# Attention and a split-precision feed-forward on one core: one stage after the other, or token block by token block

**Profile.** How to read it: one execution, slowest core, us unless ns; L and a number is a source line. 1 busy time by engine, 2 the same in 40 slices (tenths; PEclk the granted TensorE clock), 3 DMA queues, 4 the chain that set the end, 5 groups by cost and what they waited for, 6 DMA issues and landing times.

```text
span 843.7 us, 10450 instructions
## 1 busy us (share of the span) xinstructions
PE 780.1 (92%) x3636; PEld 645.7 (77%) x3636; DVE 411.5 (49%) x624; ACT 290.2 (34%) x487; POOL 339.6 (40%) x275
## 2 busy tenths in 40 slices
PE   1489887899889999999999999999999999999998
PEld 0288776788878787788888888888888888788886
DVE  4998999997435765746553212212122122121222
ACT  5676566754244435345532111111111111111110
POOL 2665655572157333580005154262462452520210
PEclk9976778775789999999999999999999999999999
DMA  3213211320041111130001020120110101000111
GB/s 102 64 60 103 75 59 59 92 88 20 1 152 51 50 50 50 50 102 12 0 0 51 1 62 24 38 63 14 50 43 27 56 26 37 12 13 0 50 35 52
DMA packets 22627, 39.94 MB, mean 47 GB/s; under 512 B 2880, under 2 KB 10688, under 8 KB 22592
## 3 DMA queue, kind: packets, MB, share of 16 engines
q1 hardware_dynamic: 20768, 33.20, 12.9%
q0 software_dynamic: 1824, 6.29, 2.3%
HBM read 37.10 MB, written 2.36 MB: 47 GB/s over the span
## 4 chain that ended last, share of the span: by engine, by line
PE 66%; issue 2%; DVE 2%; POOL 1%; DMA 0%; DVEq 0%; POOLq 0%
PE o_bank L911 11%; PE h_bank L911 11%; PE o_bank L913 11%; PE o_bank L912 11%; PE h_bank L913 11%; PE h_bank L912 11%; POOL wh L137 0%; DVE gl L845 0%; DVE acc L859 0%; DMA dpe<-dp 0%; DVE gf L839 0%; DVE sp L833 0%; DVE yo L863 0%; POOL wl L140 0%; DVE yo L903 0%
## 5 line engine op out<-in xcount | busy, mean ns | idle before, releaser
L888 DVE SCALAR_TENSOR_TENSOR gl<-h_bank,gh 128x512 fp32r<-128x512 f32 x96 | 66.4, 691 | 295.0 <-ACT gh L811 295.0
L911 PE MATMUL h_bank<-xh,wl 128*128 (+1 forms) x432 | 171.9, 398 | 3.6 <-DVE ones L823 3.5
L911 PE MATMUL o_bank<-gh,wl 128*128 128x512 f32 x432 | 170.0, 394 | 3.9 <-DVE gl L845 3.9
L811 ACT ACTIVATE gh<-h_bank 128x512 fp32r<-128x512 f32 x96 | 57.4, 598 | 337.4 <-PE h_bank L913 337.4
L913 PE MATMUL h_bank<-xh,wh 128*128 (+1 forms) x432 | 171.2, 396 | 0.0
L912 PE MATMUL h_bank<-xl,wh 128*128 (+1 forms) x432 | 170.3, 394 | 0.0
L913 PE MATMUL o_bank<-gh,wh 128*128 128x512 f32 x432 | 168.9, 391 | 0.0
L912 PE MATMUL o_bank<-gl,wh 128*128 128x512 f32 x432 | 168.8, 391 | 0.0
L140 POOL TENSOR_TENSOR wl<-stg,wh 128x512 f32 (+1 forms) x72 | 98.3, 1366 | 9.6 <-POOL wh L137 7.6
L911 PEld LDWEIGHTS o_bank<-gh,wl 128*128 128x128 f32 x432 | 81.1, 188 | 23.7 <-DVE gl L845 5.6
L911 PEld LDWEIGHTS h_bank<-xh,wl 128*128 128x128 f32 x432 | 81.7, 189 | 22.7 <-issue 3.9
(11 more groups left out here) (101 smaller groups left out, 965.9 us busy)
## 6 DMA issues: line engine op xcount, KB each, us to landing
stg<-weights SPq DMA_DIRECT2D x72, 256.0 KB, 2.6
dpe<-dp POOLq DMA_DIRECT2D x15, 256.0 KB, 3.6
t_ar<-re_rows SPq DMA_DIRECT2D x12, 192.0 KB, 2.4
t_ai<-im_rows SPq DMA_DIRECT2D x12, 192.0 KB, 2.5
t_q<-q_rows SPq DMA_DIRECT2D x12, 192.0 KB, 3.7
t_k<-k_rows SPq DMA_DIRECT2D x12, 192.0 KB, 3.8
t_v<-v_rows SPq DMA_DIRECT2D x12, 192.0 KB, 2.6
yo<-dp POOLq DMA_DIRECT2D x3, 768.0 KB, 4.8
```

Of the source, the lines that this page charges most:

```text
L811: act.activation(gh[:, f % NH, :], h_bank[f % NH][:], ACT.Relu).then_inc(g_hi, 1)
L888: dve.scalar_tensor_tensor(gl[:, f % NH, :], h_bank[f % NH][:], 0.0, gh[:, f % NH, :].bitcast(F32), ALU.max, ALU.subtract).then_inc(g_read ...
L911: pe.matmul(dst, wt_l, in_h, start=start, stop=False)
```

**Starting point.**

| | before |
|---|---|
| device time, median of three | 848.58 us |
| span of the profiled execution | 843.7 us |
| TensorE matmul, busy | 780.1 us, 92% |
| VectorE, busy | 411.5 us, 49% |
| ScalarE, busy | 290.2 us, 34% |
| GpSimd, busy | 339.6 us, 40% |
| first h_bank matmul starts at | 233.75 us |
| GpSimd, t_q scaled (128x384), mean of one | 1364 ns |
| GpSimd, t_k scaled (128x384), mean of one | 1209 ns |
| GpSimd, one multiplication into kp (128x384), mean of one | 1206 ns |
| GpSimd, wl of a 128x512 piece in the feed-forward, mean of one | 1330 ns |

**Computes.**

```python
def _attn_ref(q, k, v, a_re, a_im):            # B, H, S, D = 2, 8, 768, 48
    mag = np.sqrt(a_re * a_re + a_im * a_im)
    scale = np.minimum(mag, 0.999) / (mag + 1e-06)
    a_re_n, a_im_n = (a_re * scale, a_im * scale)
    for t in range(S):
        new_re = ar * S_re - ai * S_im         # ar, ai: a_re_n, a_im_n at t, by row of the state
        new_im = ar * S_im + ai * S_re
        S_re, S_im = (new_re + outer(k_t, v_t), new_im)
        y[:, :, t] = q_t @ S_re

def _moe_ref(x, w_in, w_out):                  # x: 1536 x 384, w_in: 384 x 2048
    h = x @ w_in
    g = np.maximum(h, 0.0) + np.log1p(np.exp(-np.abs(h)))
    return g @ w_out

def _moe2_ref(x, domain_probs, w1, w2):        # w1: 4 x 384 x 1024
    p = domain_probs / (domain_probs.sum(-1, keepdims=True) + 1e-09)
    for e in range(4):
        out += p[:, e:e + 1] * (np.maximum(x @ w1[e], 0.0) @ w2[e])
```

**Modification.** The feed-forward goes block by block: for one block of 512 tokens all 48 tiles (16 softplus, 32 relu) run, then the next block. Four chunks of attention come ahead of the first tile. The eight others are placed in fixed steps among the tiles of the block before theirs. Weights are loaded and split again for each block, tile by tile, into a ring of six; ScalarE makes the high part. There are two h_banks in place of four, LAG is 2 in place of 3, and b_x serves the sums, both transposes, the scores and the outputs of a placed chunk. The state is added up in PSUM, and outputs come out with tokens as columns, without a transpose after them. The inner operations of the attention are partly merged. A separate path for very strong decays is still there and doesn't run with these inputs.

```diff
-LAG = 3
+N1 = NS1 * NF
+PER_TB = NST * NF
+TILES = NTB * PER_TB
+LAG = 2
+AHEAD = 3
+RING = 6
+NSTG = 4
+NG = 3
+SPACING = 8
+LEAD = 12
...
+        def steps_at(n):
+            bases = [(c, PER_TB * (c // CPB - 1) + LEAD + SPACING * (c % CPB)) for c in range(CPB, CHUNKS)]
+            return [(c, n - b) for c, b in bases]
...
+            # ScalarE
+                for n in range(TILES):
+                    tb, i, _ = place(n)
+                    if i < N1:
+                        exp_of(n)
+                        if i:
+                            high_of(n - 1)
+                        if i == N1 - 1:
+                            high_of(n)
+                            second_input(tb)
+                    else:
+                        act.wait_ge(h_ready, n + 1)
+                        wait_sem(act, o_done, n - NG + 1)
+                        act.activation(gh[:, n % NG], h_bank[n % 2][:], ACT.Relu).then_inc(g_hi, 1)
+                    if n + AHEAD < TILES:
+                        split_high(n + AHEAD)
...
+                    for c, s in steps_at(n):
+                        if s == -1:
+                            squares(c)
+                        if s == 0:
+                            inverse_root(c)
+                            log_eps(c)
+                        if s == 2:
+                            inverse(c)
+                        if s == 4:
+                            act.preload_act_table_set("trig_and_small")
+                            half_angle(c)
+                        if s == 5:
+                            to_round(c)
+                        if s == 6:
+                            sine_cosine(c)
+                            act.preload_act_table_set("natural_log_exp_and_others")
+                            grow_shrink(c)
+                        if s == 8:
+                            evict_k(c)
+                        if s == 9:
+                            evict_q(c)
+                        if s == 11:
+                            high_rows(c)
+                            keep_state(c)
...
+            # GpSimd
+                def scale_rows(c):
+                    landed(pool, "q", c)
+                    wait(pool, "grow", c + 1)
+                    pool.tensor_tensor(t_q[:, c % 2], t_q[:, c % 2], grow[:], ALU.mult).then_inc(done["q_e"], 1)
+                    landed(pool, "k", c)
+                    wait(pool, "shrink", c + 1)
+                    pool.tensor_tensor(t_k[:, c % 2], t_k[:, c % 2], shrink[:], ALU.mult).then_inc(done["k_e"], 1)
+                def keys(c):
...
+                    pool.tensor_tensor(kp[:, c % 2], pairs(t_k[:, c % 2]), turned(c), ALU.mult
+                                       ).then_inc(done["k_p"], 1)
+                def split_low(n):
+                    pool.wait_ge(w_hi, n + 1)
+                    pool.tensor_tensor(wl[:, n % RING], stg[:, n % NSTG], wh[:, n % RING].bitcast(F32), ALU.subtract
+                                       ).then_inc(w_lo, 1)
...
+                for n in range(TILES):
+                    if n + AHEAD < TILES:
+                        split_low(n + AHEAD)
...
+                    for c, s in steps_at(n):
+                        if s == 7:
+                            scale_rows(c)
+                            keys(c)
...
+            # VectorE
+                def minus_abs(n):
+                    dve.wait_ge(h_ready, n + 1)
+                    wait_sem(dve, h_free, softplus_at(n) - 1)
+                    dve.tensor_scalar(sp[:, n % 2].bitcast(U32), h_bank[n % 2][:].bitcast(U32), 0x80000000, None,
+                                      ALU.bitwise_or).then_inc(e_in, 1)
+                def add_relu(n):
+                    dve.wait_ge(e_log, softplus_at(n) + 1)
+                    wait_sem(dve, g_ready, n - 1)
+                    dve.scalar_tensor_tensor(gf[:, n % 2], h_bank[n % 2][:], 0.0, sp[:, n % 2], ALU.max, ALU.add
+                                             ).then_inc(h_free, 1)
+                def low_of(n):
+                    dve.wait_ge(g_hi, n + 1)
+                    dve.wait_ge(h_free, softplus_at(n) + 1)
+                    dve.tensor_tensor(gl[:, n % NG], gf[:, n % 2], gh[:, n % NG].bitcast(F32), ALU.subtract
+                                      ).then_inc(g_ready, 1)
...
+                for n in range(TILES):
+                    tb, i, _ = place(n)
+                    if i < N1:
+                        minus_abs(n)
+                        if i:
+                            add_relu(n - 1)
+                        if i > 1:
+                            low_of(n - 2)
...
+                        if i == N1 - 1:
+                            add_relu(n)
+                            low_of(n - 1)
+                            low_of(n)
+                            second_input(tb)
+                    else:
+                        relu_low(n)
+                        if i >= N1 + NF and i % NF == LAG - 1:
+                            end_expert(tb, (i - N1) // NF - 1)
+                    for c, s in steps_at(n):
+                        if s == 0:
+                            power(c)
+                        if s == 1:
+                            magnitude(c)
+                            log_step(c)
+                        if s == 3:
+                            tangent(c)
+                            negative(c)
+                        if s == 4:
+                            angle(c)
+                            rows(c)
+                        if s == 5:
+                            fraction(c)
+                        if s == 7:
+                            keep_row(c)
+                            queries(c)
+                        if s == 10:
+                            causal(c)
+                        if s == 11:
+                            low_rows(c)
...
+            # TensorE
+                def first_product(n):
+                    tb, i, group = place(n)
+                    pe.wait_ge(w_lo, n + 1)
...
+                    if n >= 2 and (n - 2) % PER_TB < N1:
+                        pe.wait_ge(h_free, softplus_at(n - 2) + 1)
+                    else:
+                        wait_sem(pe, g_ready, n - 1)
...
+                    mm.then_inc(h_ready, 1)
+                def second_product(n):
+                    group = place(n)[2]
+                    pe.wait_ge(g_ready, n + 1)
...
+                for n in range(TILES):
+                    tb, i, _ = place(n)
+                    first_product(n)
+                    for c, s in steps_at(n):
+                        if s == 5:
+                            add_up(c)
+                        if s == 8:
+                            turn_k(c)
+                        if s == 9:
+                            turn_q(c)
+                        if s == 10:
+                            score(c)
+                        if s == 11:
+                            attend(c)
+                            add_state(c)
+                    if n >= LAG and i not in (N1, N1 + 1):
+                        second_product(n - LAG)
+                    if i == N1 - 1:
+                        second_product(n - 1)
+                        second_product(n)
```

More of the change, by code:

```diff
@@ L12 @@
+import math
 from contextlib import ExitStack
@@ L122, in heads @@
[L122 to L132, removed]
@@ L147, in build @@
[L147 to L153, removed]
+        fast = ExitStack()
@@ L164, in pipeline, with wait_sem @@
[L164 to L174, removed]
-        with ExitStack() as ps:
-            bank = [ps.enter_context(nc.psum_tensor(f"bank{i}", [P, 512], F32)) for i in range(8)]
-            b_l, b_p, b_tr, b_y, b_st = bank[0], bank[1], bank[2:6], bank[6], bank[7]
+        def wait_sem(eng, s, count):
+            if count > 0:
+                eng.wait_ge(s, count)
@@ new lines, in landed, with starts_batch, ends_batch, rows_to @@
+        def landed(eng, name, c):
+            eng.wait_ge(done[f"ld_{name}{c % 2}"], 16 * (c // 2) + 16)
+        def starts_batch(c):
+            return c % CB == 0
+        def ends_batch(c):
+            return c % CB == CB - 1
+        def rows_to(c):
+            return c - c // CB
+        def kept_to(c):
+            return sum(not ends_batch(i) for i in range(c + 1))
+        def carries(c):
+            return c >= CPB - 1 and not ends_batch(c)
+        def carried_to(c):
+            return sum(carries(i) for i in range(c + 1))
@@ new lines, in _ @@
+                for n in range(NSTG):
+                    load_weights(n)
+                load_rows(2)
+                load_rows(3)
+                load_values(2)
+                load_values(3)
+                load_weights(NSTG)
+                load_weights(NSTG + 1)
+                for n in range(TILES):
+                    tb, i, _ = place(n)
+                    if n + NSTG + LAG < TILES:
+                        load_weights(n + NSTG + LAG)
+                    for c, s in steps_at(n):
+                        if s == -4:
```

(255 more changed lines are left out.)

1268 lines of the change are left out of this document (675 added, 593 removed).

**After the run.** The edit cost 17.1% of the run time.

The changed kernel takes 993.50 us, the median of four runs (991.97 to 996.08), against 848.96 us for the kernel before (four runs, 848.23 to 852.95). The ratio is 1.171, with a 95% interval of 1.166 to 1.176. The profiled execution took 993.61 us, and its span is 991.4 us, 147.7 us more than before.

What follows compares the result with a forecast made beforehand. The feed-forward's two products were taken to bound the kernel where they run. 88 + 597 + 58 + 105 + 40 + 10 = 898 us, less overlap, 885 us of span and 890 us; predicted 888 us, range 850 to 932.

Steps and rivals of the forecast that it cites:

- each of the three costs named as added to TensorE's path: On TensorE: eight other chunks' matmuls +58 us, softplus waits for the low part +105 us, placed chunks' chains +40 us.
- The feed-forward's own 597 us: Feed-forward's two products on TensorE: 2592 matmuls at 0.230 us each take 597 us, kept by the change.
- the way past 930 us: Whole kernel: waits that lower TensorE's granted clock would take the time past 930 us.
- The start: Ahead of the feed-forward: only four chunks remain, so the first product comes at about 88 us, 146 us earlier.
- The wait for the low part: Softplus tiles: second product waits for VectorE's low part behind minus_abs, 2.5 us in 14 tiles of three blocks, +105 us.
- The attention's matmuls: Eight placed chunks on TensorE: 84 matmuls a chunk, about 0.1 us each at full clock, about +58 us.
- a reduction "for narrow ones": Placed attention matmuls: 84 a chunk make 8 us, less for narrow ones; no separate size given.
- The chains of the placed chunks: Eight placed chunks: chains, such as GpSimd's before turn_k, don't fit between their steps; 5 us a chunk, +40 us.
- Less some overlap of the waits: Sum of terms: 898 us less some overlap of the waits, say 885 us of span.
- Block changes and the end: The three block changes and the kernel's end add 10 us.
- The way to a faster kernel that was named: Chunk chains mostly hidden, attention matmuls falling into softplus waits: 835 us; a faster kernel was given chance 0.10.

**Why the prediction missed the time.**

The change was forecast slower, at 888 us with a range of 850 to 932; it took 993.5 us. The direction held, and each of the three costs named as added to TensorE's path was found there. But the sum missed by 105 us, and the largest part of the miss is a term said to stay as it was: the feed-forward's own matmuls.

**The main cause.** The earlier start of the feed-forward saved 139.0 us, and two things cost more than that. The first is the eight chunks placed among the tiles: with them left out, the kernel took 831.4 us, 162 us less by the medians and 170 us less between the two profiled executions (821.1 us in place of 991.4). Of the 170 us, 84.2 are their matmuls on TensorE and 55.4 are waits for chains that don't fit between their steps. Most of the rest are feed-forward matmuls that take 28.8 us longer in all, about 20 of it at half clock. The second is the softplus tiles' low part: TensorE waits 94.5 us in 42 waits, as VectorE writes it behind an operation that needs TensorE's newest product. With VectorE's low_of ahead of minus_abs alone the kernel took 907.0 us, 86.5 us less.

**The feed-forward's own 597 us, said to be kept:** this is the step that failed, and the largest single miss. Its matmuls took 646.7 us, 50 us more. The forecast took over the rate of a dense stretch at a granted clock of 1.00, while its other terms put gaps of 2 us and more into 42 tiles and longer ones at the chunks. After the first h_bank matmul the clock is at half for 119 us (5.8 us in the kernel before). It costs 43 us on all matmuls, 35 of them here. The gaps' effect on the clock was named in one sentence as the way past 930 us, and not counted. Another 10 us are the ends of the matmuls ahead of the 62 waits, about 0.16 us each, and 5 us were there before the change, when these matmuls took 601.7 us and not 597.

That the gaps bring the half clock is shown for 30 softplus tiles: with eight matmuls that nothing needs put into each of their gaps, half clock in them went from 30.7 us to 0 and their time from 206.7 to 193.4 us, with 240 matmuls more. The remaining 88 us of half clock, 51 of them in the relu tiles with chunks, had no such test; in the kernel with nothing placed, the same relu tiles had none. The Trainium skill, "TensorE: Matmul & The Clock Gate", section "Part 1: The HAM clock gate", says that a hardware block sets the clock "based on how busy the PE has been recently". The trace agrees: the granted clock was 0.90 in ten of these tiles and 1.00 with their gaps filled.

**The start, forecast at about 88 us:** 94.7 us. The four first chunks follow at 12.0 us each, where they took 15.4 us before. In the six other kernels measured, whose start is the same, it came at 94.4 to 99.0 us, so the term was 6 to 11 us low.

**The wait for the low part, forecast at +105 us (2.5 us in each of 42 tiles):** 94.5 us in 42 waits. A plain one is 1.98 us in the profile. Counted as the forecast did, from when the next matmul could have started, it is 2.14 us; the low part took 0.68 us and not the 1.06 us of the row used. Those in tiles with a chunk's magnitudes are up to 6.7 us and weren't foreseen, so part of the closeness is two errors that offset each other. That a distance of three hid it before holds too: with LAG 3 put back the waits for the low part were 4.7 us. The time then came to 929.8 us and not lower, as 61 us of other waits grew to 103 us; a likely cause, not tested by itself, is that the weight ring's slots come free later.

**The attention's matmuls, forecast at +58 us:** 84.2 us. There are 684, as forecast within 12; at full clock they start every 0.111 us, which is 76 us. The 0.1 us of the estimate was somewhat low, and a reduction "for narrow ones", which had no row behind it, was worth little: in the changed kernel only 96 of the 684 have 48 columns, at 0.08 us each, as the outputs now come with 128 columns. The other 8 us are matmuls at half clock.

**The chains of the placed chunks, forecast at +40 us:** 55.4 us, 34.8 at turn_k and 20.6 at add_up. At turn_k the cause is as described: GpSimd scales two tiles and multiplies 768 columns (1.00, 1.00 and 2.35 us) and TensorE stands up to 4.8 us. At add_up the profile names no releaser for most of the time. With the turns one tile later, and the chunks started one tile earlier, the kernel took 955.0 us, 38.5 us less, and both waits were halved.

**"Less some overlap of the waits":** the terms had summed to 898 us of span, and 13 us were taken off with no row behind it. Nothing overlapped. The attention's matmuls could have filled the softplus waits only if they were issued there, and by the placement none is: counted from 0, a chunk's first matmul comes in tile 17 of a block at the earliest, and the last softplus tile is tile 15. So the terms stand one behind another on TensorE, and the two edits (low_of first, turns later) saved 86.5 and 38.5 us singly and 125.5 us together.

**Block changes and the end, forecast at +10 us:** about 16 us, 9.6 after the last matmul (3.9 before) and 6.0 at first products. Against the 885 us of span forecast, the misses add up: start 7, feed-forward matmuls 50, attention matmuls 26, low part -10, chains 15, block changes and end 6, overlap 13, together 106 us (991.4 - 885). The forecast's own sum gives 890 us, 2 more than the 888 it names.

**The way to a faster kernel that was named (835 us, waits hidden)** didn't come. Even with both edits, the kernel took 868.0 us, ratio 1.023 (1.018 to 1.029) to the one before: 80 us of attention matmuls, 59 us of waits and 61 us at half clock are left against the 139 us saved. What it would take to get under the kernel before wasn't tried.

**What to carry to other kernels.**

Work that is moved from ahead of a saturated engine to among its instructions is not hidden if it runs on that engine: count its own time at full, then each cross-engine step that must fit between two places, and compare the sum with what the earlier start saves. It fills a wait only if it is issued where the wait is. When a software pipeline's distance is shortened, walk each helper engine's order with the new number: an operation that the next product needs must not stand behind one that waits for the newest product. And a rate measured in a dense stretch isn't carried into one with gaps without pricing the clock.

**What the runs showed of the hardware.**

In ten softplus tiles of the changed kernel (69.95 us), TensorE idled 1.98 us in each of them, and the granted clock averaged 0.90. Matmuls that nothing needed, placed in these gaps, held it at 1.00, and the stretch got shorter by 5.4 us. Idle time on TensorE was followed by slower work to a larger extent than forecast: in the whole kernel 156 us of waits after the first product came with 43 us lost to the clock.
